# TensorE's attention loop folded from two turns and a written-out first chunk into three turns, and the rows of the gate parts placed by DMA

### Which function is being tuned?

```python
def _attn_ref(q, k, v, i_gate, f_gate, o_gate):
    ...
    for t in range(S):
        m_new = np.maximum(f_gate[:, :, t] + m, i_gate[:, :, t])
        f_stab = np.exp(f_gate[:, :, t] + m - m_new)
        i_stab = np.exp(i_gate[:, :, t] - m_new)
        m = m_new
        C = f_stab[..., None, None] * C + i_stab[..., None, None] * np.einsum('bhd,bhe->bhde', vt, kt)
        n = f_stab[..., None] * n + i_stab[..., None] * kt
        h_tilde = np.einsum('bhde,bhe->bhd', C, qt)
        denom = np.maximum(np.abs(np.einsum('bhd,bhd->bh', n, qt)[..., None]), 1.0)
        y[:, :, t] = sigmoid(o_gate[:, :, t]) * h_tilde / denom
    return y

x = _attn_ref(...)                            # to (2, 768, 320)
u = x + (relu(x^T @ w_tok1) @ w_tok2)^T       # token mixer, 768 -> 256 -> 768
x = u + relu(u @ w_ch1) @ w_ch2               # channel mixer, 320 -> 1536 -> 320
h = gelu_tanh(x @ w_in); u, v = halves of h   # 320 -> 1024
return x + (u * (w_sg @ layernorm(v) + b_sg)) @ w_out
```

### Which lines change?

TensorE's code for the attention becomes one hardware loop of three turns, each with both kinds of chunk. A register counts the turns; steps that a turn doesn't have (the gains and sums of the chunk before, in turn 0; the transposed weights of parts 1 and 2, outside turns 0 and 1) are jumped over by its value. Semaphores that the first turn waits on are credited once at the start, so that the waits in the body hold for chunk 0 as well. The order within chunk 0 changes: its exponents come ahead of its scores, and its products come behind the exponents and scores of chunk 1. The rows of gate parts 1 and 2 are no longer placed by matmuls into PSUM (and, for part 2, copied to SBUF by ScalarE), but by nine small SBUF-to-SBUF DMAs a part from SyncE's queue, after VectorE zeroed the padding; gate part 0 is placed by matmuls as before. Chunk 0's pieces go straight to the tile MS0, and ScalarE copies those of chunk 1 to MS1.

```diff
-    def part_banks(p):
+    placed_bank = bank(HD, 0)[0:MK, 0:3 * T].rearrange("p (c t) -> p c t", t=3 * T)
...
+    def weight_bank(p):
...
-        n = c1 - c0
-        split_at = min(n, 2)
-        wbank = bank(EX if p else HD, 1)[:, 3 * T if p == 2 else 0:]
-        xs = [(a, z, bank(EX if p == 2 else HD, i)[0:MK, 0:(z - a) * 3 * T].rearrange("p (c t) -> p c t", t=3 * T))
-              for i, (a, z) in enumerate(((c0, c0 + split_at), (c0 + split_at, c1))) if z > a]
-        return xs, wbank[:, 0:3 * G * n]
+        return bank(EX if p == 2 else HD, 1)[:, 0:3 * G * (c1 - c0)]
...
+        def put_parts(p):
...
+            c0, c1 = GATE_PARTS[p]
+            sp.wait_ge(m_ready, p + 1)
+            x = part_x[:, 0:c1 - c0, :]
+            chunks = lambda t: t[:, c0 * L:c1 * L].rearrange("g (c l) -> g c l", l=L)
+            for k in range(3):
+                lower, upper = (slice(r, r + G) for r in (k * G, BOFF + k * G))
+                sp.dma_start(x[lower, :, 0:T], chunks(M)[:, :, 0:T]).then_inc(placed[p], 16)
+                sp.dma_start(x[upper, :, 0:T], chunks(M)[:, :, T:L]).then_inc(placed[p], 16)
+                sp.dma_start(x[upper, :, T:], chunks(A)).then_inc(placed[p], 16)
...
+        sp.wait_ge(part_padded, 1)
+        put_parts(1)
...
+            if c == 2:
+                sp.wait_ge(part_r_ready, 2)
+                put_parts(2)
...
-        act.activation(credit[:, 5:6], credit[:, 4:5], ACT.Exp)
+        act.activation(credit[:, 5:6], credit[:, 4:5], ACT.Exp).then_inc(exp_ready, B)
+        act.activation(credit[:, 9:10], credit[:, 4:5], ACT.Copy).then_inc(ma_moved, 1)
...
+        act.wait_ge(ma_ready, 6)
+        act.wait_ge(eyes_ready, 2)
+        act.activation(MS[1][0:MK, :], MA[0:MK, 1, :], ACT.Copy).then_inc(ma_moved, 1)
...
             if c == 0:
-                act.wait_ge(w_turned, 3)
-                for c0, c1, x in part_banks(2)[0]:
-                    n = c0 - GATE_PARTS[2][0]
-                    act.activation(part_x[0:MK, n:n + c1 - c0, :], x, ACT.Copy).then_inc(part_kept, 1)
                 weights(2)
...
+        for k, (s, n) in enumerate(((p_ready, B), (weighed, B), (carried, 1))):
+            dve.memset(credit[:, 6 + k:7 + k], 0.0).then_inc(s, n)
...
-            if p < 2:
-                dve.wait_ge(placed, p + 1)
-                x = part_banks(p)[0][0][2]
+            if p == 0:
+                dve.wait_ge(placed[0], 1)
+                x = placed_bank
...
-                dve.wait_ge(part_kept, 2)
+                dve.wait_ge(placed[p], 144)
...
+            dst = MS[0][:, :].unsqueeze(1) if p == 0 else MA[:, c0:c1, :]
...
-                dve.scalar_tensor_tensor(out=MA[rows, c0:c1, to:to + cols.stop - cols.start], in0=part_m[rows, 0:n, cols], scalar=mask2[rows, :],
+                dve.scalar_tensor_tensor(out=dst[rows, :, to:to + cols.stop - cols.start], in0=part_m[rows, 0:n, cols], scalar=mask2[rows, :],
...
-            dve.wait_ge(exp_ready, B * c + b + 1)
+            dve.wait_ge(exp_ready, B * (c + 1) + b + 1)
...
-            dve.wait_ge(carried, c + 1)
+            dve.wait_ge(carried, c + 2)
...
         three_parts(0)
+        dve.memset(part_x[0:BOFF, :, :], 0.0).then_inc(part_padded, 1)
         sums(1)
...
-        def put_parts(p):
-            c0, c1 = GATE_PARTS[p]
-            xs, w = part_banks(p)
-            pe.wait_ge(m_ready, p + 1)
-            if p == 1:
-                pe.wait_ge(part_r_ready, 1)
-            if p == 2:
-                pe.wait_ge(exp_ready, B * p)
-            for a, z, x in xs:
-                m = M[:, a * L:z * L].rearrange("g (c u t) -> g c u t", u=U, t=T)
-                for u in range(U):
-                    pe.matmul(x[:, :, 0:T], place[:, u, :], m[:, :, u, :], start=(u == 0), stop=(u == U - 1))
-                ins = pe.matmul(x[:, :, T:], place[:, 1, :], A[:, a * L:z * L].rearrange("g (c t) -> g c t", t=L), start=True, stop=True)
-            ins.then_inc(placed, 1)
+        def put_first():
+            x = placed_bank[:, 0, :]
+            pe.wait_ge(m_ready, 1)
+            for u in range(U):
+                pe.matmul(x[:, 0:T], place[:, u, :], M[:, u * T:(u + 1) * T], start=(u == 0), stop=(u == U - 1))
+            pe.matmul(x[:, T:], place[:, 1, :], A[:, 0:L], start=True, stop=True).then_inc(placed[0], 1)
...
-            w = part_banks(p)[1]
+            w = weight_bank(p)
...
-            if p == 1:
-                pe.wait_ge(exp_ready, B)
...
-        now, ahead, twice, twice_ahead, keys_at = [counter(name, first) for name, first in (
-            ("now", 1), ("ahead", 2), ("twice", B), ("twice_ahead", 2 * B), ("keys_at", 128))]
...
-        def chunk(j):
...
-            pe.wait_ge(ks_ready, ahead)
-            pe.wait_ge(v1_ready, ahead)
-            pe.wait_ge(carried, now)
-            pe.reg_add(ahead, ahead, 1)
+        gained, carried_on, next_chunk, next_twice, summed_twice, keys_at, turn_now = [counter(name, first) for name, first in (
+            ("gained", 1), ("carried_on", 1), ("next_chunk", 1), ("next_twice", B), ("summed_twice", B), ("keys_at", 64), ("turn_now", 0))]
...
+        def gain_step(j):
...
+            pe.wait_ge(ks_ready, gained)
+            pe.wait_ge(v1_ready, gained)
+            pe.wait_ge(carried, gained)
+            pe.reg_add(gained, gained, 1)
...
-            pe.wait_ge(w_ready, 3)
-            pe.wait_ge(ma_moved, now)
-            pe.wait_ge(exp_ready, twice_ahead)
-            exponents(MS[1 - j])
-            pe.wait_ge(turned_loaded[1 - j], keys_at)
-            pe.wait_ge(p_ready, twice_ahead)
-            pe.reg_add(now, now, 1)
-            scores(1 - j)
-            pe.wait_ge(carrier_ready, now)
-            pe.wait_ge(updated, twice_ahead)
-            pe.reg_add(twice_ahead, twice_ahead, 2)
...
+        def score_step(j):
+            pe.wait_ge(ma_moved, next_chunk)
+            pe.wait_ge(exp_ready, next_twice)
+            pe.reg_add(next_chunk, next_chunk, 1)
+            exponents(MS[j])
+            pe.wait_ge(turned_loaded[j], keys_at)
+            pe.wait_ge(p_ready, next_twice)
+            pe.reg_add(next_twice, next_twice, B)
+            scores(j)
...
+        def sum_step(j):
+            pe.wait_ge(carrier_ready, carried_on)
+            pe.wait_ge(updated, summed_twice)
+            pe.reg_add(carried_on, carried_on, 1)
...
-            pe.wait_ge(weighed, twice)
-            pe.reg_add(twice, twice, 2)
+            pe.wait_ge(weighed, summed_twice)
+            pe.reg_add(summed_twice, summed_twice, B)
...
         pe.wait_ge(place_set, 2)
-        put_parts(0)
+        put_first()
         pe.wait_ge(selb_ready, 1)
         turn_weights(0)
-        pe.wait_ge(turned_loaded[0], 64)
-        scores(0)
-        pe.wait_ge(ma_ready, 3)
-        pe.wait_ge(w_ready, 1)
+        pe.wait_ge(ones_set, 2)
+        pe.wait_ge(ks_padded, 2)
+        pe.wait_ge(state_zeroed, 1)
         pe.wait_ge(sel_ready, 2 * B)
...
         pe.wait_ge(eyes_ready, 1)
-        exponents(MA[:, 0, :])
-        put_parts(1)
-        pe.wait_ge(ones_set, 2)
-        pe.wait_ge(ks_padded, 2)
-        pe.wait_ge(state_zeroed, 1)
-        pe.wait_ge(ks_ready, 1)
-        pe.wait_ge(v1_ready, 1)
-        gains(0)
-        turn_weights(1)
-        pe.wait_ge(part_r_ready, 2)
-        pe.wait_ge(p_ready, B)
-        products(0)
-        pe.wait_ge(ma_ready, 6)
-        pe.wait_ge(eyes_ready, 2)
-        pe.wait_ge(w_ready, 2)
-        exponents(MA[:, 1, :])
-        pe.wait_ge(turned_loaded[1], 64)
-        scores(1)
-        pe.wait_ge(updated, U)
-        pe.wait_ge(carrier_ready, 1)
-        carries(0, (St[0], St[1]))
-        put_parts(2)
-        turn_weights(2)
-        with pe.Fori(0, (NC - 2) // 2):
-            for j in (1, 0):
-                chunk(j)
+        pe.wait_ge(ma_ready, 3)
+        with pe.Fori(0, NC // 2):
+            with pe.If_ne(turn_now, 0):
+                with pe.If_eq(turn_now, 1):
+                    pe.wait_ge(exp_ready, 3 * B)
+                    turn_weights(2)
+                gain_step(1)
+                pe.wait_ge(w_ready, 3)
+            score_step(0)
+            with pe.If_ne(turn_now, 0):
+                sum_step(1)
+            with pe.If_eq(turn_now, 0):
+                pe.wait_ge(w_ready, 1)
+                turn_weights(1)
+            gain_step(0)
+            score_step(1)
+            pe.wait_ge(w_ready, 2)
+            sum_step(0)
+            pe.reg_add(turn_now, turn_now, 1)
             pe.reg_add(keys_at, keys_at, 64)
...
         pe.wait_ge(v1_ready, NC)
-        pe.wait_ge(carried, last)
+        pe.wait_ge(carried, NC)
         gains(last % 2, both=False)
...
         carries(last % 2, (St[2 * (last % 2)], St[2 * (last % 2) + 1]))
-        pe.wait_ge(p_ready, B * NC)
-        pe.wait_ge(weighed, B * last)
+        pe.wait_ge(p_ready, B * (NC + 1))
+        pe.wait_ge(weighed, B * NC)
         products(last % 2)
```

(23 more changed lines are left out.)

### What does the profiler show before the change?

One profiled execution on the slowest core, in us unless ns is written; L12 is line 12 of the kernel. 1 busy time (PEld: TensorE's weight loads), 2 busy tenths in 40 slices (PEclk: granted clock), 3 DMA queues, 4 the chain that ended last, 5 costly groups with the idle time before them and its releaser, 6 DMA issues.

```text
span 345.1 us, 8188 instructions
## 1 busy us (share of the span) xinstructions
PE 326.9 (95%) x3384; PEld 313.4 (91%) x3384; DVE 171.8 (50%) x355; ACT 137.8 (40%) x252; POOL 144.1 (42%) x172
## 2 busy tenths in 40 slices
PE   3898688999999999999999999999999999999996
PEld 2786578999999999999999999988899988899996
DVE  8956557746343154315331541159863339943432
ACT  8425739635431043104310433158931037931110
POOL 7662979787840060006000106516773124823230
PEclk9966969999999999999999999999999999999999
DMA  5988678503340001000200001300000100010002
GB/s 147 270 241 310 215 210 183 172 0 96 123 120 2 0 16 75 0 0 11 80 0 0 0 2 32 137 0 1 2 0 22 38 0 3 0 58 2 0 21 95
DMA packets 11547, 23.16 MB, mean 67 GB/s; under 512 B 1184, under 2 KB 7072, under 8 KB 11520
## 3 DMA queue, kind: packets, MB, share of 16 engines
q1 hardware_dynamic: 11520, 22.78, 22.4%
HBM read 20.81 MB, written 1.97 MB: 66 GB/s over the span
## 4 chain that ended last, share of the span: by engine, by line
PE 85%; DVE 4%; ACT 3%; issue 3%; POOL 2%; DMA 2%; SPq 0%; POOLq 0%; ACTq 0%; DVEq 0%
PE expo L1157 16%; PE score L1157 12%; PE head L1157 6%; PE head L1411 4%; PE head L1410 4%; PE head L1409 4%; PE gain L1157 3%; PE gain L1364 2%; PE gain L1221 2%; PE expo L1462 2%; PE expo L1461 2%; PE expo L1460 2%; PE score L1411 2%; PE score L1409 2%; PE score L1410 2%
## 5 line engine op out<-in xcount | busy, mean ns | idle before, releaser
L629 POOL COPY X<-x2c 128x960 f32<-128x960 f32 x4 | 3.9, 986 | 82.6 <-DVE x2c L1070 82.6
L803 ACT ACTIVATE hidh<-expo 128x384 fp32r<-128x384 f32 x32 | 15.7, 492 | 45.1 <-PE expo L1157 45.1
L1157 PE MATMUL expo<-uh,ch1h 128*128 128x384 f32 x96 | 32.7, 340 | 0.0
L1157 PE MATMUL expo<-ul,ch1h 128*128 128x384 f32 x96 | 32.1, 335 | 0.0
L1040 DVE SCALAR_TENSOR_TENSOR hidl<-expo,hidh 128x384 fp32r<-128x384 f32 x32 | 17.8, 557 | 26.5 <-ACT hidh L803 26.5
L1409 PE MATMUL head<-ch2h,hidh 128*128 128x320 f32 x96 | 30.2, 314 | 0.0
L1411 PE MATMUL head<-ch2h,hidl 128*128 128x320 f32 x96 | 29.7, 309 | 0.0
L1410 PE MATMUL head<-ch2l,hidh 128*128 128x320 f32 x96 | 29.6, 309 | 0.0
L656 POOL TENSOR_TENSOR gtl<-tmp,gth 128x384 fp32r<-128x384 f32 x14 | 14.8, 1063 | 28.7 <-ACT gth L870 28.7
L870 ACT ACTIVATE gth<-tmp 128x384 fp32r<-128x384 f32 x14 | 7.3, 525 | 37.6 <-DVE tmp L1120 37.6
L1157 PE MATMUL expo<-uh,ch1l 128*128 128x384 f32 x64 | 21.4, 334 | 0.0
(11 more groups left out here) (307 smaller groups left out, 1048.8 us busy)
## 6 DMA issues: line engine op xcount, KB each, us to landing
stage<-w_sgT_dram SPq DMA_DIRECT2D x3, 768.0 KB, 4.2
kr<-kn_dram SPq DMA_DIRECT2D x6, 320.0 KB, 4.9
kt<-kT_dram SPq DMA_DIRECT2D x12, 160.0 KB
qt<-qT_dram SPq DMA_DIRECT2D x12, 160.0 KB
vr<-vn_dram SPq DMA_DIRECT2D x6, 320.0 KB, 6.3
X<-on_dram SPq DMA_DIRECT2D x6, 320.0 KB, 5.7
stage<-w_ch_dram SPq DMA_DIRECT2D x3, 640.0 KB, 4.3
out_dram<-yo SPq DMA_DIRECT2D x12, 160.0 KB, 1.8
```

What stands on the lines that cost most here:

```text
L803: act.activation(hidh[:, f, :], WIDE[wide_n(0, f) % 3][:, 0:CK], ACT.Relu).then_inc(hi_ready, 1)
L1157: ins = pe.matmul(bank, a, x, start=(n == 0), stop=(n == len(terms) - 1))
```

### What were the times without the change?

| what | value |
|---|---|
| median of 3 runs (lowest to highest) | 348.77 us (345.51 to 355.54) |
| the profiled execution: its own time / its span | 346.88 us / 345.1 us |
| PE busy, whole span | 326.9 us (95%) |
| PE busy and granted clock, 10 to 20 us | 10.00 us, 0.86 |
| 20 to 30 us | 8.16 us, 0.67 |
| 30 to 40 us | 8.69 us, 0.79 |
| 40 to 50 us | 7.20 us, 0.72 |
| 50 to 60 us | 8.97 us, 0.94 |
| 60 to 140 us | 9.61 us or more in each 10 us, 1.00 |
| share of the DMA engines' time in use, 10 to 20 / 20 to 30 / 30 to 40 us | 0.91 / 0.99 / 0.69 |
| maxima of gate part 1 (chunks 1 and 2) on VectorE | 10.18 to 10.92 us |
| median from issue to landing of a 320 KB load of keys / values | 4.9 / 6.3 us |
| one DMA issue on SyncE's queue | 0.33 to 0.49 us |

### What happened to the run time?

Run time went up by 2.9%.

The changed kernel took 357.50 us (median of 4, 354.91 to 358.72), the kernel before 347.94 us beside it (median of 4): 9.6 us more, a ratio of 1.0289 with a 95% interval of 1.0196 to 1.0382. The ratios here leave out disturbed executions, in which the chip was in a slower state (here one of the kernel before, 355.54 us), so they can differ from the ratio of the two medians. The profiled executions took 354.91 and 346.88 us, spans of 353.1 and 345.1 us, so the profiles show 8.0 of the 9.6 us.

A forecast was written before the change was run, and what follows sets the result against it. TensorE, busy without a break behind the attention, passes on any delay of the attention's end: 3.3 us lost at chunk 2's exponents, 1.5 to 2 us regained from instruction gaps, about +1.5 us in sum; 350.3 us, range 345 to 357.

The forecast's parts named there:

- Where it counts: Behind the attention TensorE is busy without a break, so moving the attention's end, near 66 us, moves the kernel's end equally.
- The landing of part 1: Gate part 1's small DMAs land at 17 to 19 us; chunk 1's exponents start at about 20.7 us instead of 18.65.
- The loads behind the DMAs in the same queue: Later loads issued behind the parts' DMAs on SyncE's queue: the prediction gave no term for waits on them.
- Chunk 2's exponents at 34.5 us: In the attention, part 2's split runs from about 30.9 to 34.1 us; chunk 2's exponents start 3.3 us later.
- Fewer gaps in the instruction stream: TensorE's instruction gaps of 2.6 and 1.8 us: with less code fetched, 1.5 to 2 us vanish or hide in waits.
- The ways to be slower that the forecast named: Five jumps each cost a 1.6 or 1.8 us gap (about 358 us), or parts land 4 us later; over 2% slower: 0.16.

### Why was the prediction wrong?

The main cause of the slowdown is the placing of the gate parts by eighteen small DMAs. With that alone in the old straight code, two undisturbed executions took 355.5 and 358.1 us against 348.2 us, about as much as the whole change (357.5 against 347.9 us). With the DMAs taken out of the changed kernel again, the folded loop alone cost 5.2 us (353.4 against 348.2 us, ratio 1.0151), so on top of the loop the DMAs cost 4 to 5 us, and on top of the DMAs the loop cost next to nothing, as far as two executions tell. The two don't add up, because both hold up the same point: chunk 1's exponents started at 18.65 us before, at 23.91 us with the DMAs alone, at 25.65 us with the loop alone, and at 24.78 us with both. In the changed kernel the instruction gap at the jump was 2.06 us, and it fell into time in which part 1 had not landed anyway: TensorE waited another 3.78 us for it afterwards.

- **Where it counts: right.** The forecast said that every us at the attention's end is a us at the kernel's end. TensorE's busy time behind it is 275.22 us before and 275.26 us after; the last chunk's gains moved by 7.8 us and the profiled time by 8.0 us.
- **The landing of part 1: right mechanism, wrong size.** The forecast let part 1 land at 17 to 19 us and chunk 1's exponents start at 20.7 us. Its own terms (maxima at 11.4 us, nine issues of 0.35 us, 4.9 to 6.3 us to land) come to about 19.5 to 20.9 us, so the sum was too low before anything was measured. Measured, the first issue came at 12.66 us, nine issues took 7.0 us and not 3.1 (0.59 us each at the least, two of them 0.8 and 1.7 us), and the landing took only some 2 us more. Part 1 had landed at 21.6 us and the exponents started at 24.78 us: 6.1 us late, not 2.1. With part 1 alone placed so, the kernel took 0.8% longer (interval 0.3 to 1.3%).
- **The loads behind the DMAs in the same queue: left out.** This is the step that failed. The forecast put waits for later loads at nothing. Up to chunk 2's exponents it came out right (34.40 us, 34.5 forecast, 3.2 us late); the rest of the 7.8 us came behind them. At chunk 2's scores TensorE waited 4.4 us for q, which made the delay 7.7 us, and at those of chunk 3 another 3.9 us. SyncE issued chunk 2's loads at 18.09 us before and at 33.15 us after the change. The last 7.5 us of that are the second nine issues, which stand ahead of them; the first 7.5 us come from part 1's late landing: the second set waited for maxima that VectorE computes behind part 1's split, and the change also put a copy of part 1's pieces on ScalarE ahead of the copy of q that SyncE waits for (ended at 25.60 us, 18.03 before). With the loads moved ahead of part 2 they were issued at 25.65 us, and chunk 2's scores had no wait left. But that left the time within the noise (ratio 1.024 against 1.029), and issuing the parts from ScalarE's queue did too (1.025): part 2 then landed 6 us after its last issue, and the state waited for it. That the queue delays the loads is shown; no run showed that this delay alone can be bought back.
- **Chunk 2's exponents at 34.5 us: the right number for a wrong reason.** They started at 34.40 us. But the forecast let them wait for the split of part 2, which holds chunks 3 to 5; that split only began at 34.40 us. Chunk 2 lies in part 1. What put them there was the late start of chunk 1 (6.1 us) and a shorter stretch behind it: 9.6 us to chunk 2's exponents, 12.6 before. This was luck.
- **Fewer gaps in the instruction stream: right, and too small to matter.** The forecast gave back 1.5 to 2 us. The gaps fell from 5.7 to 2.6 us, and it shows: the shorter stretch above has 0.5 us of them instead of 1.8 (and no longer the 1.7 us of placing by matmuls), and where the kernel before had gaps of 1.80 and 0.99 us in chunk 3's scores and chunk 2's products, the delay went from 11.1 back to 8.6 us. The waits for data took more.
- **The ways to be slower that the forecast named.** It named five jumps of 1.6 or 1.8 us each, or the parts landing 4 us later than reckoned, gave 358 us for five gaps, and a chance of 0.16 to a slowdown of over 2%. The parts did land 2.6 to 4.6 us later than its 17 to 19 us. The jumps are real, but not five of them: one jump over 128 matmuls cost 6.4 us in the old code alone, and the one over the sums 6.8 us in two gaps with the loop alone; behind later jumps the gaps were 0.5 us or less. That 358 us is near the measured 357.5 us is luck, since the time came out of late DMAs, late loads and one large gap, largely side by side. The chance was too small for two mechanisms that both were in view.

### What carries over to other kernels?

In this case a small DMA cost its issuing queue more than a large one (0.59 against 0.33 us), so a change that swaps a few matmuls for many small DMAs has to be priced by what stands behind them in that queue, not only by when they land. Look also at what a load waits for before it is issued: with the DMAs taken out again, chunk 2's loads still came at 26.4 us instead of 18.1, as they waited for a copy on another engine. A jump over code cost 6.8 us of gaps while the first loads filled the DMA engines, and 4.3 us with fewer loads in flight, so near the start of a kernel it can cost several us. Undo each half of a change alone: two delays at the same point hide each other.

### What did the runs show of the hardware?

- Issuing a SBUF-to-SBUF DMA of 16 partitions took 0.59 us on SyncE's queue and 0.61 us on ScalarE's, against 0.33 us for a 160 KB load of q; 8 KB and 24 KB pieces took the same time to issue. A few single issues of either kind took 1.0 to 1.8 us.
- A taken jump over 128 matmuls, put into straight code, stopped TensorE for 6.4 us while the DMA engines were in use for 0.91 of 10 to 20 us. In the folded loop without the DMAs of the parts it was 6.8 us in two gaps at 0.91, and 4.3 us in two gaps at 0.54, when the next loads were held back. The jumps back to the loop's start in the changed kernel showed gaps of 0.5 us or none.
- A small DMA issued from a second queue landed 6 us after its issue (34.97 to 40.9 us) while the large loads of the first queue kept the DMA engines full.
